# Experts: the four stationary buffers at byte offsets 448, 128, 0 and 384 modulo 512 in place of 320

### Which function is being tuned?

```python
x = attn_out.transpose(0, 2, 1, 3).reshape(B * S, H * D)      # 2304 x 512
expert_idx = np.argmax(logits, axis=1)                        # one of 8 experts
for e in range(E):
    mask = expert_idx == e
    h = np.maximum(x[mask] @ w1[e], 0.0)                      # 512 -> 1024
    out[mask] = gate_w[mask, None] * (h @ w2[e])              # 1024 -> 512
...
h = x @ w_in                                                  # dense block, 512 -> 2048
return (h - np.tanh(h)) @ w_out                               # 2048 -> 512
```

### Which lines change?

The buffers of the expert stage, from `x_hi` on, are no longer taken one after the other from the allocator. They are put by hand from the next multiple of 512 bytes on (a helper, `spots`, hands out addresses in steps of 32 bytes), in another order and with three unused spares between. A 128 x 128 slice of a stationary buffer is 512 bytes in every partition, so all slices of a buffer share its offset modulo 512. Before, all four started at 320; after it `h_hi` starts at 0, `x_lo` at 128, `h_lo` at 384 and `x_hi` at 448. `h_row` and `y_row` move along.

```diff
-        x_hi = sb("x_hi", [P, DC, P], F32R)
-        x_lo = sb("x_lo", [P, DC, P], F32R)
-        h_row = sb("h_row", [P, 2, 512])
-        h_hi = sb("h_hi", [P, FC, P], F32R)
-        h_lo = sb("h_lo", [P, FC, P], F32R)
-        y_row = sb("y_row", [P, D])
+        put = spots(nc, -(-nc.sbuf_base // 512) * 512)
+        h_hi = put("h_hi", [P, FC, P], F32R)
+        put("spare_x", [P, 32])
+        x_lo = put("x_lo", [P, DC, P], F32R)
+        put("spare_h", [P, 64])
+        h_lo = put("h_lo", [P, FC, P], F32R)
+        put("spare_r", [P, 16])
+        x_hi = put("x_hi", [P, DC, P], F32R)
+        h_row = put("h_row", [P, 2, 512])
+        y_row = put("y_row", [P, D])
```

### What does the profiler show before the change?

One profiled execution on the slowest core, in us unless ns is written; L12 is line 12 of the kernel. 1 busy time (PEld: TensorE's weight loads), 2 busy tenths in 40 slices (PEclk: granted clock), 3 DMA queues, 4 the chain that ended last, 5 costly groups with the idle time before them and its releaser, 6 DMA issues. The chain is left out here.

```text
span 1044.6 us, 20526 instructions
## 1 busy us (share of the span) xinstructions
PE 974.9 (93%) x6840; PEld 900.4 (86%) x6841; DVE 661.6 (63%) x1120; ACT 586.1 (56%) x1148; POOL 639.1 (61%) x515
## 2 busy tenths in 40 slices
PE   3899999999999799999999967999999999999996
PEld 2889899899898678888888747899999999999995
DVE  5677777777776871111111106989888878888785
ACT  2667777777776642222222215877656666665653
POOL 1998878878820059659959119145556556565553
PEclk9899999999999899999999998999999999999999
DMA  8767656566751475414432024010101001010000
GB/s 250 192 193 202 180 154 178 174 162 170 226 173 36 141 232 181 162 61 142 141 104 99 30 71 154 1 41 1 42 1 41 31 12 41 1 42 23 19 22 20
DMA packets 55945, 108.32 MB, mean 104 GB/s; under 512 B 17984, under 2 KB 23616, under 8 KB 53568
## 3 DMA queue, kind: packets, MB, share of 16 engines
q1 hardware_dynamic: 49088, 89.93, 29.2%
q0 software_dynamic: 3440, 11.27, 3.4%
q10 hardware_dynamic: 3344, 6.13, 1.7%
HBM read 61.89 MB, written 17.03 MB: 76 GB/s over the span
## 5 line engine op out<-in xcount | busy, mean ns | idle before, releaser
L1927 POOL TENSOR_TENSOR g_raw<-g_raw 128x128 f32<-128x128 f32 x64 | 70.1, 1095 | 164.3 <-DVE g_raw L1981 164.2
L1736 PE MATMUL hd_ps<-y_hi,w_hi 128*128 128x256 f32 x576 | 162.1, 281 | 1.2 <-DVE y_lo L1997 1.1
L1736 PE MATMUL hd_ps<-y_hi,w_lo 128*128 128x256 f32 x576 | 161.3, 280 | 0.0
L1736 PE MATMUL hd_ps<-y_lo,w_hi 128*128 128x256 f32 x576 | 161.3, 280 | 0.0
L1772 PE MATMUL m_ps<-wo_hi,g_hi 128*128 128x256 f32 x448 | 129.2, 288 | 6.3 <-DVE g_lo L1990 6.2
L1040 DVE TENSOR_REDUCE neg_max<-ps 128x1 f32<-128x576 f32 x144 | 108.1, 751 | 29.6 <-PE ps L586 27.0
L1056 DVE TENSOR_TENSOR pt_lo<-ps,pt_hi 128x512 fp32r<-128x512 f32 x144 | 99.3, 690 | 42.7 <-ACT pt_hi L803 40.9
L1772 PE MATMUL m_ps<-wo_hi,g_lo 128*128 128x256 f32 x448 | 126.2, 282 | 0.0
L1772 PE MATMUL m_ps<-wo_lo,g_hi 128*128 128x256 f32 x448 | 125.9, 281 | 0.0
L803 ACT ACTIVATE pt_hi<-ps 128x512 fp32r<-128x512 f32 x144 | 87.0, 604 | 59.6 <-PE ps L633 58.1
L1840 ACT ACTIVATE g_hi<-g_raw 128x896 fp32r<-128x896 f32 x64 | 61.0, 952 | 96.1 <-POOL g_raw L1932 96.1
(11 more groups left out here) (262 smaller groups left out, 2679.9 us busy)
## 6 DMA issues: line engine op xcount, KB each, us to landing
k_st<-qk_split SPq DMA_DIRECT2D x64, 288.0 KB, 4.8
raw_qk<-in_qk SPq DMA_DIRECT2D x14, 1152.0 KB, 5.2
w_stage<-in_w SPq DMA_DIRECT2D x28, 512.0 KB, 3.7
q_st<-qk_split SPq DMA_DIRECT2D x60, 144.0 KB, 3.4
y_rows<-y_row ACTq DMA_DIRECT2D x20, 256.0 KB, 2.3
raw_v<-in_v SPq DMA_DIRECT2D x32, 128.0 KB, 2.3
w_stage<-in_w_in SPq DMA_DIRECT2D x8, 512.0 KB, 3.7
wo_raw<-in_w_out SPq DMA_DIRECT2D x8, 512.0 KB, 5.5
```

Source lines behind the costliest of these rows:

```text
L1736: op = nc.tensor.matmul(hd_ps[step % DEPTH][:, k * G:(k + 1) * G], w[:, c, cols], y[r][:, c % 2, :], start=c == 0 and k == 0 and h == 0, s ...
L1927: nc.gpsimd.tensor_tensor(g[:, S1, :], g[:, G21, :], g[:, G22, :], ALU.add).then_inc(sum_step, 1)
```

### What were the times without the change?

| What | Value |
|---|---|
| Median of 3 runs | 1046.27 us |
| The profiled execution's own time | 1046.65 us |
| Span of the profile | 1044.6 us |
| TensorE busy, matmuls | 974.9 us (93%) |
| TensorE busy, weight loads | 900.4 us (86%) |
| VectorE / ScalarE / GpSimd busy | 661.6 / 586.1 / 639.1 us |
| Mean granted TensorE clock | 0.983 |
| Stores of `y_row`, one for each token tile | 20 |

### What was predicted before the run?

TensorE was taken to bound the expert stage. The sum had one term, the 15 ns per step: likeliest no change (1046.3 - 0 us), a fair gain 5 us, a collision 1051 us; forecast 1045.5 us, range 1037 to 1050.

### Did it help?

The kernel needs nearly the same time, 0.4% more.

The change makes the kernel slower: 1051.53 us in the median of 14 runs (1048.12 to 1055.33), against 1046.72 us in the median of 14 runs of the kernel before. The ratio is 1.004, 95% interval 1.0028 to 1.0052, which is 2.9 to 5.4 us. The profiled execution has a span of 1048.9 us, 4.3 us more than before. Medians and ratios here leave out one execution of a later run, 1596.17 us at a mean granted clock of 0.564, which belongs to a slower state.

What follows compares the result with a forecast made beforehand.

Steps and rivals of the forecast that it cites:

- The bound: In the expert stage TensorE sets the pace: its matmuls follow without idle time at full granted clock, other engines have slack.
- no sign of a dependence: Expert and dense stages: loads take 188 ns and matmuls 394 ns alike, so no change, 1046.3 - 0 us, is likeliest.
- The comparison: Expert-stage loads from h_lo at 320 against dense-stage g_hi and g_lo, which can't both be at 320: all 188 ns.
- The term: About 15 ns of each of 960 expert-stage steps are not columns: 14.6 us at most to give back; a third, 5 us, fair.
- The other side: New offsets bring a collision that 320 avoids: 5 ns more on each of 960 steps, 1051 us; chance of slower 0.17.

### Why was the prediction wrong?

The main cause of the loss: in the expert stage a step from one 512-column matmul to the next takes 233.3 ns in place of 228.9, because the stationary operands, whose loads overlap the streaming of the weights, stand at other distances from those weights modulo 512 bytes. A tile of 128 tokens takes 12.513 us in place of 12.345, and 20 tiles make 3.4 us of a measured 2.9 to 5.4. With the same hand-made placement and all four buffers back at offset 320 the tile took 12.347 us and the kernel 0.9998 times the time of before.

That it is the distance and not the offset as such is shown by moving the weights from 128 to 192. With the stationary buffers left at 0 (x) and 128 (h) the steps went from 232.5 to 233.3 ns and from 227.5 to 229.2; two runs at one distance differ by up to 0.8 ns, so the second change counts more than the first. With x moved to 192 and h to 64, which exchanges their distances of 384 and 0, the steps were exchanged too: x fell from 232.5 to 228.3 ns and h rose from 227.5 to 232.3.

Point by point:

- **The bound, right.** The prediction took TensorE's steps to set the pace of the stage. The whole change in pace stands in them: in the 20 us from 460 us on TensorE is busy throughout at a granted clock of 1.00 in both kernels, with 98 matmuls in place of 100.
- **The step that failed: "no sign of a dependence".** It read the load's duration (188 ns) and the matmul's modelled duration (394 ns) in two stages, found them equal and took no change as the likeliest case. So it put the whole term at nothing. These two figures do not see the cost: in the changed kernel a load is still 188 ns and the matmul with x_lo is 395, while the distance between starts grew by 4.4 ns. The Trainium skill says why the second is weak, in "Perfetto Trace Analysis", section "Tensor Engine Instruction (MATMUL, LD_WEIGHTS)": the end of a TensorE instruction is estimated there, not observed. The trace agrees: the matmuls are shown 0.39 us long with starts 0.23 us apart, and the length moved by 1 ns where the starts moved by 4.4.
- **The comparison was no test.** The two stages were compared as if they differed in offset. By the addresses that the kernel allocates, the weights of the dense rows that it read stand at 128 and the high part `g_hi` at 320, which is the same distance of 192 as in the expert stage; only the low part differed (at 416). A better comparison lay in the same trace (below).
- **The term was read as a gain alone.** The 15 ns of a step that are not columns were called the most that a better place could give back, 14.6 us (unrounded, 228.9 less 213.3, it is 15.6 ns and 15.0 us), and no strong reason for a loss was seen. In the runs with the high and the low part of an operand at one offset (an equal pair) the step lies between 227.2 and 233.4 ns, and 228.9 was the place before: 1.7 ns from the best and 4.5 from the worst. There was more room to lose than to win, and of the 15.6 ns, 13.9 remain at the best place seen (227.2 less the 213.3 that the prediction counts for the columns).
- **The other side was sized nearly right.** The sentence on a collision that 320 avoids took 5 ns on 960 steps, 4.8 us, and came to 1051 us. The steps grew by 4.4 ns and the tiles by 3.4 us in all; the time is 1051.53 us. That the total fits to half a microsecond is partly luck, as the measured loss is known only to 2.9 to 5.4 us. This side was given a chance of 0.17.

The better comparison: the last of the eight weight buffers of the dense stage's second product stands at 320 and not at 128, which puts the high part at a distance of 0 and the low part at 96. Its 12 matmuls take 2.56 us from the first start to the last, those of the seventh buffer, at 128, 2.52 us:

```profile
682.79 0.39 PE L1749 MATMUL m_ps<-wo_hi,g_hi 128*128 128x512 f32 x1
...
685.31 0.39 PE L1749 MATMUL m_ps<-wo_hi,g_lo 128*128 128x512 f32 x1
...
688.36 0.40 PE L1749 MATMUL m_ps<-wo_hi,g_hi 128*128 128x512 f32 x1
...
690.92 0.39 PE L1749 MATMUL m_ps<-wo_hi,g_lo 128*128 128x512 f32 x1
```

From the third start to the last the steps are 232.6 ns for the eighth and 228.9 for the seventh, and in every kernel that was run the eighth has 232.6 or 232.7. The sign of a dependence that the prediction did not find was in the distances between starts in the trace that it read.

How the 4.4 ns come about is shown in part. x_hi went to 448, a distance of 320, where an equal pair takes 233.4 ns; h_hi went to 0, a distance of 384, where an equal pair takes 232.5. The low parts went to 128 and 384, which are the two quickest places in an equal pair (227.5 and 227.2), and it bought nothing: the changed kernel's products take 233.3 and 233.2. With 320 and 0 crossed in both pairs it was worse than at either offset, 234.4 and 233.7 ns against 228.9 and 232.5. In the four unequal pairs that were run in the expert stage the step is at least that of the worse half, to 0.1 ns, and up to 1.9 ns more. But a difference does not always cost: the dense stage's pair at distances of 192 and 288 settles at 228.9 ns, as an equal pair at 192 does. Costs per load that simply add up are excluded (to explain the changed kernel they needed 235.8 ns at 448 and 235.3 at 384; the runs gave 233.4 and 227.2). What in the chip makes the step depend on these distances, and why an unequal pair can cost more than its halves, no run here shows; it stays open. So does why, in the kernel before, the last x product and the h product behind it ran at 233.35 ns with all buffers in their places.

Of the 4.3 us between the two profiled executions 2.8 stand in the first 17 tiles. The entry of the stage was 2.0 us longer after the change, with a granted clock of 0.73 in place of 0.91, and what is left goes the other way. As far as the runs tell, the entry is not the offsets' doing: with all four back at 320 it was 1.1 us longer in the profiled execution, at 0.84, and the median time was that of before.

### What carries over to other kernels?

Where a stationary operand is loaded for every matmul, its place against the moving operand modulo 512 bytes can matter: here it was worth up to 2.7% of the step (227.2 to 233.4 ns). In the expert stage the best steps had the high and the low part at the same distance, 0 or 256; a kernel with both products there was not run, and no placement that was run beat the kernel before. Read such effects from the distance between the starts of matmuls over many steps; the durations of loads and matmuls in the profile did not show them (1 ns where the starts moved by 4.4). Two products can also change in opposite directions and leave the time as it was: with both parts of x at 0 and both of h at 128 the steps were 232.5 and 227.5 ns, and the time 1.0000 of that before. So each product has to be measured by itself.

### What did the runs show of the hardware?

TensorE's pace depends on where its two operands stand against each other: with the stationary buffers untouched, moving the weights by 64 bytes changed the steps by 0.8 and 1.7 ns. The Trainium skill says in "SBUF — State Buffer", section "Who interferes with whom", that TensorE has two independent read ports, for the moving operand and for loads, and that only the port pair that VectorE and GpSimd share causes contention. The runs do not agree with that in full: TensorE's step of about 230 ns varies by 6.2 ns with the relative place of its own two operands, equal pairs alone counted. Whether the two streams of reads meet at a port or elsewhere, no run shows.

The pattern is fine and, in a running stream, repeatable: over the 16 tiles that were averaged the mean step of a product varied by no more than 1 ns from tile to tile in a kernel, though the executions differed by several microseconds. So one trace separated cases that differed by 0.05 us in a tile. It is not fixed by the place alone: behind a break of 0.82 us two products of the kernel before ran 4.5 ns a step slower than all others at the same place.
